# Moving the BITS matmuls and the max transpose to other places in the order of an attention head

### What does this kernel compute?

```python
q_bits = (np.einsum('bhsd,dk->bhsk', q, proj) > 0).astype(np.int64)
k_bits = (np.einsum('bhsd,dk->bhsk', k, proj) > 0).astype(np.int64)
powers = 2 ** np.arange(n_bits)                       # n_bits = 6
mask = (q_bits * powers).sum(-1)[..., :, None] == (k_bits * powers).sum(-1)[..., None, :]
scores = np.where(mask, scale * q @ k.transpose(0, 1, 3, 2), -1000000000.0)
scores = scores - np.max(scores, axis=-1, keepdims=True)
attn = np.exp(scores)
attn = attn / (np.sum(attn, axis=-1, keepdims=True) + 1e-09)
attn_out = np.matmul(attn, v)
# then x = elu(x @ w_in) @ w_out, then a routed layer of 8 experts
```

### What was edited?

BITS goes from the fifth step of a head to the end of the fourth, and MAX_T from behind the first half of the fifth step's weighted matmuls to ahead of them. On VectorE `bits` goes ahead of the second `low_probs`. Nothing is added or removed.

```diff
     plan = [[[], [("MAX", a, 0)], [("T", b, 0)]], [[], [("MAX", a, 1)], [("MAX", a, 2)]],
-            [[], [("MAX", a, 3)], [("MAX", a, 4)]], [[], [("MAX", a, 5)], []],
-            [[], [("MAX_T", a, 0)], [("BITS", b, 0)]], [[], [], []]][s]
+            [[], [("MAX", a, 3)], [("MAX", a, 4)]], [[], [("MAX", a, 5)], [("BITS", b, 0)]],
+            [[("MAX_T", a, 0)], [], []], [[], [], []]][s]
...
                 low_probs(QT * h + ON_DVE[0])
                 if h + 1 < HEADS:
                     minus_maxima(h + 1)
-                low_probs(QT * h + ON_DVE[1])
                 if h + 2 < HEADS:
                     bits(h + 2)
+                low_probs(QT * h + ON_DVE[1])
```

### Where does the old version spend its time?

How to read it: one execution, slowest core, us unless ns; L and a number is a source line. 1 busy time by engine, 2 the same in 40 slices (tenths; PEclk the granted TensorE clock), 3 DMA queues, 4 the chain that set the end, 5 groups by cost and what they waited for, 6 DMA issues and landing times.

```text
span 695.6 us, 9823 instructions
## 1 busy us (share of the span) xinstructions
PE 643.9 (93%) x3632; PEld 593.1 (85%) x3632; DVE 369.3 (53%) x495; ACT 326.2 (47%) x505; POOL 245.5 (35%) x206
## 2 busy tenths in 40 slices
PE   3889999989999999999999999999999985999996
PEld 3688888888888888999999999999999965999995
DVE  6787777777777775356431223222322256556442
ACT  2366666766676668555443334233423330343330
POOL 5134476677776768804110012000004007412111
PEclk9699999999999999999999999999999986999999
DMA  7663464646464420452020002000356781999100
GB/s 169 148 135 84 106 159 115 161 113 147 114 155 126 102 70 17 144 159 91 1 91 1 1 0 90 0 0 0 116 214 244 245 318 57 317 381 329 73 11 25
DMA packets 67960, 84.00 MB, mean 121 GB/s; under 512 B 34260, under 2 KB 44500, under 8 KB 67920
## 3 DMA queue, kind: packets, MB, share of 16 engines
q1 hardware_dynamic: 66640, 79.83, 38.7%
q0 software_dynamic: 1280, 3.65, 1.6%
HBM read 56.64 MB, written 8.44 MB: 94 GB/s over the span
## 4 chain that ended last, share of the span: by engine, by line
PE 75%; DVE 11%; issue 5%; ACT 4%; DMA 3%; SPq 0%; POOL 0%; POOLq 0%; DVEq 0%; ACTq 0%
PE banks L1241 19%; PE banks L1252 19%; PE banks L1365 8%; PE banks L1380 6%; PE banks L1174 4%; DVE probs_lo L866 4%; PE banks L1205 3%; PE banks L1207 3%; PE banks L1206 3%; PE banks L1189 3%; PE banks L1190 3%; DVE k_hi_rows_T L835 2%; DVE q_hi_rows_T L835 2%; ACT o_and_den L690 2%; DMA y_rows<-y 2%
## 5 line engine op out<-in xcount | busy, mean ns | idle before, releaser
L1241 PE MATMUL banks<-x_hi,w_split 128*128 (+1 forms) x512 | 141.7, 337 | 0.0
L935 DVE SCALAR_TENSOR_TENSOR g<-exp_min_h,banks 128x384 f32<-128x384 f32 x64 | 35.5, 554 | 188.7 <-ACT exp_min_h L741 188.7
L512 POOL TENSOR_TENSOR probs_lo<-probs,probs_hi 128x768 fp32r<-128x768 f32 x64 | 107.7, 1695 | 68.0 <-ACT probs_hi L679 67.8
L1252 PE MATMUL banks<-w_split,g_hi 128*128 128x512 f32 x384 | 120.4, 394 | 0.1
L738 ACT ACTIVATE exp_min_h<-banks 128x384 f32<-128x384 f32 x64 | 31.5, 492 | 167.9 <-PE banks L1241 167.9
L671 ACT ACTIVATE probs<-banks 128x768 f32<-128x768 f32 x96 | 77.6, 809 | 67.3 <-PE banks L1190 67.3
L843 DVE TENSOR_REDUCE row_max<-banks 128x1 f32<-128x768 f32 x96 | 89.0, 951 | 28.8 <-PE banks L1174 28.7
L1241 PEld LDWEIGHTS banks<-x_hi,w_split 128*128 128x128 f32 x512 | 93.6, 188 | 2.7
L1241 PE MATMUL banks<-x_lo,w_split 128*128 (+1 forms) x256 | 86.0, 336 | 0.0
L1252 PEld LDWEIGHTS banks<-w_split,g_hi 128*128 128x128 f32 x384 | 70.6, 188 | 12.3 <-DVE g_lo L909 0.5
L679 ACT ACTIVATE probs_hi<-probs 128x768 fp32r<-128x768 f32 x96 | 80.6, 841 | 0.0
(11 more groups left out here) (163 smaller groups left out, 1030.4 us busy)
## 6 DMA issues: line engine op xcount, KB each, us to landing
expert_w<-in_moe_w SPq DMA_DIRECT2D x32, 1024.0 KB, 7.1
w_raw<-in_moe_w_in SPq DMA_DIRECT2D x16, 256.0 KB, 4.2
w_raw<-in_moe_w_out SPq DMA_DIRECT2D x16, 256.0 KB, 5.0
qk_nat<-in_q SPq DMA_DIRECT2D x16, 192.0 KB, 3.9
qk_nat<-in_k SPq DMA_DIRECT2D x16, 192.0 KB, 4.2
v_nat<-in_v SPq DMA_DIRECT2D x16, 192.0 KB, 3.9
q_hi_rows_T<-qk_hi_T SPq DMA_DIRECT2D x16, 192.0 KB, 2.8
k_hi_rows_T<-qk_hi_T SPq DMA_DIRECT2D x16, 192.0 KB, 3.1
```

The costliest lines, as they stand in the source:

```text
L512: pool.tensor_tensor(p_lo[:, n % RING, :, 0:HALF], probs[:, n % RING, :].rearrange("p (b n) -> p b n", b=2), p_hi[:, n % RING, :, 0:HALF]. ...
L1241: mm = pe.matmul(banks[:, j % 2, 0:BN], w, x, start=(c == 0 and w is hi and x is x_hi), stop=(c == KC - 1 and w is lo))
L1252: mm = pe.matmul(banks[:, 2 + t, :], g, W[:, j, part, :], start=(j == 0 and i == 0), stop=(j == FT - 1 and i == 2))
```

### How long did it take before?

| | us |
|---|---|
| median of three runs | 697.44 |
| the profiled execution, its own time | 697.44 |
| its span | 695.6 |
| TensorE busy | 643.9 (93%) |
| VectorE busy | 369.3 (53%) |
| ScalarE busy | 326.2 (47%) |
| GpSimd busy | 245.5 (35%) |
| TensorE idle before L1174 (MAX), mostly released by VectorE L835 (`bits`) | 14.0, of it 10.5 |
| TensorE idle before L1205 (weighted), released by ScalarE L690 (the output eviction) | 9.5 |

### What happened to the run time?

The edit cost 1.8% of the run time.

The kernel with the change takes 710.14 us (median of four runs, 708.23 to 710.99), against 697.38 us for the kernel before on the same chip: ratio 1.0175, 95% interval 1.0157 to 1.0194. It is slower by 12.8 us. The profiled execution took 710.3 us, its span is 708.4 us.

The account below looks back on a forecast made before the run. TensorE, nearly always busy in attention, would now wait for the bit rows at the end of a VectorE chain: plus 0.75 to 0.95 us per head, plus 10 to 13 us over fourteen heads, giving 709 us, range 702 to 714.

Parts of the forecast that it names:

- a chain from the last MAX: Attention, each head: scores five waits for MT, negated maxima and two bit operations on VectorE, until 186.8 us; TensorE ready at 184.4.
- The sum per head: Attention: a head takes 17.3 us at most, perhaps 17.1, against 16.35; plus 10 to 13 us over fourteen heads.
- the later stages: Stages after attention: claimed not to change.
- The gains that it granted: Attention, TensorE: stops for bit rows before the first maximum unit (10.5 us) and for output eviction before L1205 (9.5 us) go.
- The way to the other side: Attention: bit rows finished within about 1.25 us of weighted matmuls, only removed stops count, about 680 us; held unlikely, faster 0.05.

### Why was the prediction right?

**The main cause.** BITS, the six matmuls with the projection, stands three places ahead of the scores of a head's last step (the "last scores" below) in a ring of three PSUM buffers. So the last scores wait until VectorE has read BITS into the bit rows, a wait that was not there before: 31.1 us in fourteen heads. With BITS alone put back, and the two other parts of the change kept, the kernel took 696.42 us instead of 710.14, ratio 0.9996 to the kernel before. The move of the max transpose MAX_T alone gave 692.42 us (ratio 0.9939) and VectorE's new order alone 697.47 us (1.0003), so neither carries the loss.

**Why the wait is long.** The prediction strung up a chain from the last MAX: MAX_T, negated maxima 0.95 us, two bit operations 1.08 us each, against about 1.05 us of weighted matmuls for TensorE to run meanwhile. It put the stop at 2.4 us (186.8 less 184.4); the trace of the changed kernel has 2.17 to 2.30 us in each of fourteen heads. Two kernels changed nothing but this chain's length on VectorE. With the bit rows ahead of the negated maxima the stops fell to 16.3 us and the time to 692.87 us; with the second low part of the probabilities ahead of the bit rows they rose to 44.8 us and the time to 739.11 us. What the last scores wait for is the bit rows, and not something ahead of them. One link of the chain was not quite as told: the negated maxima start at 174.44 us, directly behind VectorE's first low part (173.46 to 174.41), and not with the end of MAX_T (begun at 174.00), and VectorE is at work almost without a pause from the last MAX on. The start came out right all the same, 3.05 us behind the last MAX where the prediction had 3.1. The Trainium skill, Perfetto Trace Analysis, section Identifying Performance Opportunities, says that the same gap repeating on the engine that should be saturated can mean that SBUF or PSUM has not enough room for the next tile. The trace agrees with the pattern: fourteen like stops, all at a unit that takes a used buffer. No run here tried another number of buffers; with the same three and another order the stops are gone.

**The sum per head.** It forecast 17.1 to 17.3 us for a head against 16.35; the trace has 17.09 (160.54 to 177.63). Fourteen heads times 0.74 us are 10.4 us. The prediction left one thing out, the clock. In the profiled execution the granted clock fell to half just after a stop of 2.17 us before the last scores at 39.71, the first of the fourteen; behind the thirteen others, of 2.17 to 2.30 us, it did not. The changed kernel in stretches of 4 us (window, length, busy time and matmuls, granted clock, DMA):

```profile
36.00:40.00 4.00, 1.83 (x12) 1.00 0.71 138
40.00:44.00 4.00, 4.00 (x16) 0.58 0.00 1
44.00:48.00 4.00, 4.00 (x27) 0.99 0.00 0
```

In its timeline ten matmuls there follow one another every 0.32 us instead of 0.18, about 1.4 us in all. The kernel before has a clock of 1.00 from 36 us to 60 us. Together that is 11.8 us, and the attention became longer by 11.9: the first matmul of the feed-forward layers starts at 291.9 us instead of 280.0. The last 0.9 us of the 12.8 lie in the later stages, which the prediction took as unchanged; where is not shown.

**The gains that it granted.** It said that BITS fills the stop for the output eviction and that the first MAX no longer waits for bit rows. Both came true: the first went from 9.5 to 0.9 us, the second from 10.5 us to nothing. Together they are 19.1 us, and the new stops of 31.1 us are what outweighs them.

**The way to the other side.** It said that if the bit rows were done in time, the removed stops alone would give about 680 us. They were not done in time in any kernel with BITS at its new place, so this figure was not tested. The nearest is the kernel with the bit rows ahead of the negated maxima: 692.87 us with 16.3 us of such stops left, so 676.6 us without them, an estimate that holds only if no other wait took their place. Such a wait did appear in a like case. For MAX_T moved alone the forecast was 683 us, with no stop left for the bit rows, and the measured time 692.42 us with 7.7 us of them. The term that was mis-sized is the second low part: 0.95 us taken, 2.37 us measured where GpSimd had begun its own low part first. In that kernel heads without this take 15.3 us, heads with it 16.3 to 16.4. A removed stop is worth only what the next wait leaves of it.

### What carries over to other kernels?

In a ring of buffers shared by different units, moving one unit changes who waits for whom: write out the order before and after, and for each unit name the one that many places ahead and the engine that empties it. A unit (BITS here) whose reader sits at the end of a long chain should not stand a ring's length ahead of a unit on the critical path; if it must, let its reader run first on the other engine (here 710.14 to 692.87 us by exchanging two operations). And a stop that goes should be priced by the next wait behind it, not by its own length.

### What was not expected of the hardware?

**A stop costs twice when the clock falls.** In the kernel with the change but the second low part of the probabilities put back ahead of the bit rows, with stops of 3.15 to 3.3 us in each of fourteen heads, the granted clock averaged 0.83 from 36 to 60 us and 0.84 from 60 to 100 us, and TensorE was busy for 659.5 us instead of the 644.1 of the kernel with the change: 15.4 us on top of 13.7 us of longer waiting. In the one with the change but MAX_T put back, with stops of 2.7 us, it was busy for 649.3 us; in the one with the bit rows ahead of the negated maxima, with stops of up to 1.5 us, for 643.1 us, and the clock was 1.00 from 36 to 300 us. Counted by matmuls that follow every 0.32 us instead of 0.18, the clock was at its lower level (0.50, which is 1.2 GHz) behind nine of the fourteen stops of 3.15 to 3.3 us, behind four of those of 2.7, behind one of those of 2.17 to 2.30, and behind none of up to 1.5. So stops of one length did and did not bring it down. The Trainium skill, TensorE: Matmul & The Clock Gate, section HAM oscillation — how this bites in real kernels, tells of repeated waits between bursts of matmuls that each send the clock back to its lower level. The trace agrees in kind, with 0.50 behind a stop of 3.15 us, but here not every stop did it.

**Two low parts at once.** The same VectorE operation, a low part of the probabilities (`low_probs`), 128x768, two inputs in SBUF, takes 0.95 us alone, 1.98 us in the kernel before and 2.37 us with MAX_T moved alone, where GpSimd began its own just before, and both times it ended 0.8 us after GpSimd's did. Where VectorE began 0.12 us ahead (52.28 and 52.40 us with MAX_T moved alone), it took its 0.96 us and GpSimd's operation 2.39 us instead of 1.70. In the kernel before, and in the changed one:

```profile
184.20 1.69 POOL L512 TENSOR_TENSOR probs_lo<-probs,probs_hi 128x768 fp32r<-128x768 f32 x1 [1.80 <-ACT probs_hi L679]
184.72 1.98 DVE L866 TENSOR_TENSOR probs_lo<-probs,probs_hi 128x768 fp32r<-128x768 f32 x1
```

```profile
175.82 1.67 POOL L512 TENSOR_TENSOR probs_lo<-probs,probs_hi 128x768 fp32r<-128x768 f32 x1 [2.31 <-ACT probs_hi L679]
177.60 0.96 DVE L866 TENSOR_TENSOR probs_lo<-probs,probs_hi 128x768 fp32r<-128x768 f32 x1
```

The Trainium skill, SBUF — State Buffer, section Who interferes with whom, says that a VectorE instruction with two inputs in SBUF contends with a GpSimd instruction that reads SBUF. These rows agree. The new order on VectorE took this operation out of GpSimd's way (busy time of its 32 instances 47.1 us before, 32.6 after), which the change did not turn into time: with that order alone the kernel took 697.47 us. That the overlap is what kept MAX_T's move from giving more is read from the trace, by its heads of 15.3 us without it and 16.3 to 16.4 us with it, and was not tried by itself.
